# The order of the first loads, useless products at the start, and the first block of the last stage begun on the rounded x

### What does this kernel compute?

```python
# attention: 4 batches, 8 heads, 576 rows, 64 wide; half of the heads see a window of 32,
# the others one of 32 with a stride of 4
scores = where(mask, q @ k.T / 8, -1e9); attn = softmax(scores); x = (attn @ v)   # -> x: 2304 x 512
# mixture of 8 experts, the best 2 of each token
noisy = x @ w_gate + log1p(exp(x @ w_noise)) * noise
top2, weights = best_two(noisy), softmax(best two)
x = sum_k weights[k] * (relu(x @ w1[e_k]) @ w2[e_k])       # w1: 8 x 512 x 1024, w2: 8 x 1024 x 512
# gated feed-forward, width 1536
g = x @ w_gate2
out = (silu(g) * (x @ w_val)) @ w_out
```

### Which lines change?

The loads: the mask is loaded in two parts, the first tile's (a sixth) ahead and the other five behind the first v; the gate weights are asked for after the third tile's k and q, and four tables of the routing after the fourth step's k and q. The first two chunks of the experts' weights are asked for once the second tile's scores are made. The products: TensorE multiplies a tile of ones by itself 12 times ahead of the first scores, 8 times ahead of the second, and 3 times after them. The last stage: for the first group the turned x lies in other banks, and its first block makes all products with the rounded x before those with the rest of x. The store of the last expert tile is issued by SP and no longer by ACT.

```diff
+        dummy = part(CB // 2).bitcast(BF16)
...
+        ps_x2_first = [bank[3][:], wide[1][:, 0, :], wide[1][:, 1, :]]
+
+        def x2_bank(n, k):
+            return ps_x2_first[k] if isinstance(n, int) and n == 0 else ps_x2[k][:]
...
@@ sync @@
+            first_mask = slice(0, PAIRS * P)
+            other_masks = slice(PAIRS * P, TPB * PAIRS * P)
             load_k(0, 0)
             load_q(0, 0)
-            sp.dma_start(masks, cm).then_inc(mask_in, 16)
+            sp.dma_start(masks[:, first_mask], cm[:, first_mask]).then_inc(mask_in, 16)
             load_k(1, 1)
             load_q(1, 1)
             sp.dma_start(cfs[:], cf).then_inc(const_in, 16)
             load_v(0, 0)
-            sp.dma_start(wgate[:], wgn).then_inc(const_in, 16)
+            sp.dma_start(masks[:, other_masks], cm[:, other_masks]).then_inc(masks_in, 16)
             load_v(1, 1)
-            sp.dma_start(cbf[:], cb).then_inc(r_const, 16)
-            sp.dma_start(noise_sb, noise).then_inc(r_const, 16)
-            sp.dma_start(crs, cr).then_inc(r_const, 16)
-            sp.dma_start(chs, ch).then_inc(r_const, 16)
+            def load_routing_tables():
+                sp.dma_start(cbf[:], cb).then_inc(r_const, 16)
+                sp.dma_start(noise_sb, noise).then_inc(r_const, 16)
+                sp.dma_start(crs, cr).then_inc(r_const, 16)
+                sp.dma_start(chs, ch).then_inc(r_const, 16)
...
                     load_k(t + 2, u)
                     load_q(t + 2, u)
+                if isinstance(t, int) and t == 0:
+                    sp.dma_start(wgate[:], wgn).then_inc(gate_in, 16)
+                if isinstance(t, int) and t == first - 1:
+                    load_routing_tables()
...
+            sp.wait_ge(m_ycopied, MT)
+            sp.dma_start(ysort[bass.ds((MT - 1) * P, P), :], y_sb).then_inc(y_out, 16)
@@ tensor @@
+            def keep_warm_first(n):
+                for _ in range(n):
+                    pe.matmul(wide[1][:, 0, 0:CB], dummy[:, 0:P], dummy, start=True, stop=True)
...
+                if isinstance(t, int) and t == 0:
+                    pe.wait_ge(dummy_made, 1)
+                    keep_warm_first(12)
+                if isinstance(t, int) and t == 1:
+                    keep_warm_first(8)
...
                 if isinstance(t, int) and t == 1:
-                    pe.wait_ge(const_in, 32)
+                    keep_warm_first(3)
+                    pe.wait_ge(const_in, 16)
+                if isinstance(t, int) and t == 2:
+                    pe.wait_ge(gate_in, 16)
...
+            def gate_val_first():
+                pe.wait_ge(w_lo, before + 2)
+                pe.wait_ge(f_xhi, GT)
+                for w, dst in enumerate((ps_g[0], ps_v[0])):
+                    for c in range(DC):
+                        a = 2 * CH * w + c * P
+                        pe.matmul(dst[:, 0:GN], wts[:, a:a + P], xin[:, 0, c, :], start=(c == 0), stop=False)
+                        pe.matmul(dst[:, 0:GN], wts[:, a + CH:a + CH + P], xin[:, 0, c, :], start=False, stop=False)
+                pe.wait_ge(f_xlo, GT)
+                for w, dst in enumerate((ps_g[0], ps_v[0])):
+                    for c in range(DC):
+                        a = 2 * CH * w + c * P
+                        mm = pe.matmul(dst[:, 0:GN], wts[:, a:a + P], xin[:, 1, c, :], start=False, stop=(c == DC - 1))
+                mm.then_inc(f_gv, 1)
...
-                gate_val(n, 0, 0)
+                if isinstance(n, int) and n == 0:
+                    gate_val_first()
+                else:
+                    gate_val(n, 0, 0)
@@ vector @@
+                    if isinstance(t, int) and t == 1:
+                        dve.wait_ge(masks_in, 16)
...
+            nc.vector.memset(dummy, 1.0).then_inc(dummy_made, 1)
@@ scalar @@
-                act.wait_ge(m_ycopied, t + 1)
-                act.dma_start(ysort[bass.ds(t * P, P), :], y_sb).then_inc(y_out, 16)
+                if not (isinstance(t, int) and t == MT - 1):
+                    act.wait_ge(m_ycopied, t + 1)
+                    act.dma_start(ysort[bass.ds(t * P, P), :], y_sb).then_inc(y_out, 16)
@@ gpsimd @@
-            pool.wait_ge(qk_in[0], 32)
+            pool.wait_ge(scores, 4)
             for c in range(2):
                 pool.dma_start(stage[c][:], raw(0, c)).then_inc(w_in[c], 16)
-            pool.wait_ge(const_in, 32)
+            pool.wait_ge(const_in, 16)
```

More of the change, by code:

```diff
@@ L126, in build @@
         rinv = sb("rinv", [QT, 2, PAIRS])
-        ARENA = 10500 + TPB * PAIRS * P // 2
+        ARENA = 10628 + TPB * PAIRS * P // 2
         early = ExitStack()
@@ L189, in build @@
         cand_room = part(MT * (E - 1))
-        assert at[0] <= ARENA - 2 * NAT * P - KR - HF // 2 - TT * (E + 32) - TPB * PAIRS * P // 2, at[0]
+        assert at[0] <= ARENA - CB // 2 - 2 * NAT * P - KR - HF // 2 - TT * (E + 32) - TPB * PAIRS * P // 2, at[0]
         at[0] = 0
@@ L234, in build @@
         ps_x2 = [bank[3], bank[0], bank[1]]
+        ps_x2_first = [bank[3][:], wide[1][:, 0, :], wide[1][:, 1, :]]
+        def x2_bank(n, k):
+            return ps_x2_first[k] if isinstance(n, int) and n == 0 else ps_x2[k][:]
         mask_in = sem("mask_in")
         const_in = sem("const_in")
+        gate_in = sem("gate_in")
+        masks_in = sem("masks_in")
+        dummy_made = sem("dummy_made")
         r_const = sem("r_const")
@@ L670, in turn_x2 @@
                 for c in range(DC):
-                    mm = pe.transpose(ps_x2[k][:, c * P:(c + 1) * P].bitcast(F32R), ya_r[k][:, c * P:(c + 1) * P], ident_r[:])
+                    mm = pe.transpose(x2_bank(n, k)[:, c * P:(c + 1) * P].bitcast(F32R), ya_r[k][:, c * P:(c + 1) * P], ident_r[:])
                 mm.then_inc(f_xturned, 1)
@@ L789, in wide_of @@
                 return v.unsqueeze(2).to_broadcast(S3)
-            dve.wait_ge(const_in, 32)
+            dve.wait_ge(const_in, 16)
             nc.vector.tensor_copy(ident_r[:], ident).then_inc(eye_copied, 1)
@@ L928, in rest_x2 @@
                 ks = slice(k * P, (k + 1) * P)
-                nc.vector.tensor_tensor(xin[:, 1, :, ks], ps_x2[k][:, 0:512].rearrange("p (c i) -> p c i", c=DC),
+                nc.vector.tensor_tensor(xin[:, 1, :, ks], x2_bank(n, k)[:, 0:512].rearrange("p (c i) -> p c i", c=DC),
                                         xin[:, 0, :, ks].bitcast(F32), ALU.subtract).then_inc(f_xlo, 1)
@@ L1081, in lead_x2 @@
                 nc.scalar.copy(xin[:, 0, :, k * P:(k + 1) * P],
-                               ps_x2[k][:, 0:512].rearrange("p (c i) -> p c i", c=DC)).then_inc(f_xhi, 1)
+                               x2_bank(n, k)[:, 0:512].rearrange("p (c i) -> p c i", c=DC)).then_inc(f_xhi, 1)
             def sigmoid(n, m, s):
```

### What did one profiled run look like?

How to read it: one execution, slowest core, us unless ns; L and a number is a source line. 1 busy time by engine, 2 the same in 40 slices (tenths; PEclk the granted TensorE clock), 3 DMA queues, 4 the chain that set the end, 5 groups by cost and what they waited for, 6 DMA issues and landing times.

```text
span 1150.0 us, 19490 instructions
## 1 busy us (share of the span) xinstructions
PE 1122.5 (98%) x6422; PEld 977.7 (85%) x6423; DVE 406.4 (35%) x706; ACT 289.4 (25%) x659; POOL 477.7 (42%) x331
## 2 busy tenths in 40 slices
PE   7999799999999999999999989999999999999998
PEld 6899677888888888888888879999999999999997
DVE  5888632222222222222222233432332323323322
ACT  5888111111111111211211222221121211211212
POOL 5875023588939394856958238320010200200000
PEclk9999899999999999999999999999999999999999
DMA  8988149777424343332434314020020200200000
GB/s 271 297 296 269 47 135 297 251 248 245 149 86 130 99 134 94 119 119 91 147 108 137 101 46 129 18 83 1 1 82 0 65 17 0 82 0 0 28 1 28
DMA packets 62881, 127.96 MB, mean 111 GB/s; under 512 B 11104, under 2 KB 22880, under 8 KB 62848
## 3 DMA queue, kind: packets, MB, share of 16 engines
q0 software_dynamic: 18128, 64.42, 18.9%
q1 hardware_dynamic: 32768, 41.34, 10.7%
q10 hardware_dynamic: 11952, 21.76, 5.5%
HBM read 94.16 MB, written 33.33 MB: 111 GB/s over the span
## 4 chain that ended last, share of the span: by engine, by line
PE 93%; DVE 3%; DMA 1%; ACT 1%; SPq 1%; issue 1%; ACTq 0%; DVEq 0%
PE bank L565 14%; PE bank L567 14%; PE bank L566 14%; PE bank L688 4%; PE bank L689 4%; PE bank L690 4%; PE wide L690 4%; PE wide L689 4%; PE wide L688 4%; PE wide L706 3%; PE wide L510 3%; PE wide L708 3%; PE wide L707 3%; PE wide L633 2%; PE bank L473 2%; PE wide L485 1%
## 5 line engine op out<-in xcount | busy, mean ns | idle before, releaser
L1141 POOL TENSOR_TENSOR wts<-stage,cfs 128x1024 fp32r<-128x1024 f32 x82 | 156.1, 1903 | 116.2 <-PE bank L567 106.5
L1143 POOL TENSOR_TENSOR wts<-stage,wts 128x1024 fp32r<-128x1024 f32 x82 | 197.2, 2405 | 6.4
L896 DVE TENSOR_TENSOR hid<-wide,hid 128x512 fp32r<-128x512 f32 x86 | 59.5, 692 | 260.1 <-ACT hid L1044 260.1
L565 PE MATMUL bank<-wts,hid 128*128 x344 | 139.3, 405 | 0.5 <-issue 0.5
L565 PE MATMUL bank<-wts,xin 128*128 x336 | 136.9, 407 | 2.0 <-DVE xin L890 1.5
L1222 POOL DMA_INDIRECT rest<-ysort,posi x36 | 35.0, 971 | 247.4 <-PE bank L671 237.7
L567 PE MATMUL bank<-wts,hid 128*128 x344 | 136.2, 396 | 0.0
L1044 ACT CAST hid<-wide 128x512 fp32r<-128x512 f32 x86 | 50.5, 588 | 337.6 <-PE wide L633 313.9
L566 PE MATMUL bank<-wts,hid 128*128 x344 | 135.2, 393 | 0.0
L567 PE MATMUL bank<-wts,xin 128*128 x336 | 132.4, 394 | 0.0
L566 PE MATMUL bank<-wts,xin 128*128 x336 | 131.7, 392 | 0.0
(11 more groups left out here) (144 smaller groups left out, 1880.3 us busy)
## 6 DMA issues: line engine op xcount, KB each, us to landing
stage<-wexp POOLq DMA_DIRECT2D x64, 512.0 KB, 4.1
ysort<-rest ACTq DMA_DIRECT2D x43, 256.0 KB, 2.0
xsort<-rest SPq DMA_DIRECT2D x40, 256.0 KB, 2.8
rest<-xsort ACTq DMA_DIRECT2D x40, 256.0 KB
stage<-wffn POOLq DMA_DIRECT2D x18, 512.0 KB, 4.1
arena<-vt SPq DMA_DIRECT2D x24, 260.0 KB, 4.7
arena<-kt SPq DMA_DIRECT2D x24, 256.0 KB, 3.7
arena<-qt SPq DMA_DIRECT2D x24, 192.0 KB, 4.7
```

The costliest lines, as they stand in the source:

```text
L565: pe.matmul(dst, lhs[:, 0, c, :], w_hi_at, start=first, stop=False)
L896: nc.vector.tensor_tensor(hT[:, 1, cs, :], wide[0][:, half, :].rearrange("p (c i) -> p c i", c=4), hT[:, 0, cs, :].bitcast(F32), ALU.subtr ...
L1141: nc.gpsimd.tensor_tensor(hi, stage[u][:], cvec(K_ONE, 1).to_broadcast([P, CH]), ALU.mult).then_inc(w_hi, 1)
L1143: nc.gpsimd.tensor_tensor(lo, stage[u][:], hi.bitcast(F32), ALU.subtract).then_inc(w_lo, 1)
```

### What were the times without the change?

| | |
|---|---|
| time, median of 3 runs (lowest to highest) | 1155.69 us (1155.17 to 1168.97) |
| the profiled execution: time, span | 1151.83 us, 1150.0 us |
| busy: TensorE, weight load | 1122.5 us (98%), 977.7 us (85%) |
| busy: DVE, ACT, POOL | 406.4 us (35%), 289.4 us (25%), 477.7 us (42%) |
| DMA | 127.96 MB, 111 GB/s over the span |
| share of TensorE in the chain that ended last | 93% |

### What was expected?

TensorE, busy 98% of the span, was taken to bound the kernel. Gains of 5 us at the start and 1.4 and 1 us in the last stage sum to 7.4 us, giving 1148.5 us, range 1144 to 1154.

### Faster or slower?

Run time went down by 0.6%.

| | median | kernel before | ratio, 95% interval |
|---|---|---|---|
| the changed kernel | 1146.07 us (1143.95 to 1151.5, 12 runs) | 1154.86 us (12 runs) | 0.994 [0.9926, 0.9954] |
| its profiled execution: time, span | 1144.09 us, 1142.3 us | 1151.83 us, 1150.0 us | |

The profiled spans differ by 7.7 us. Busy time is hardly changed: TensorE 1120.1 us (98%), weight load 974.9 (85%), DVE 405.6, ACT 289.4, POOL 477.0; DMA moved 127.97 MB. What shrank is the time in which TensorE had nothing to do (27.5 us of the span before, 22.2 us after, with the useless products counted as work) and the time in which it worked at half clock; the timelines show where.

What follows compares the result with a forecast made beforehand.

Steps and rivals of the forecast that it cites:

- 5 at the start: Start of attention: with earlier masking and a faster clock, the third tile's scores come about 5 us earlier.
- 1.4 from a shorter wait: Start of the last stage: rounded x complete at 681.34 us and ACT's idle 0.41 us gone, so TensorE starts 1.4 us earlier.
- 1 from faster products in the last stage: Last stage, behind the first product's wait: the earlier start may spare part of the 0.52 us products, about 1 us.
- The mechanism: Start: masking follows the scores at about 6 us, turning waits for exponentials, useless products bring the faster clock from about 8 us.
- masking: Start, DVE's first tile: with only that tile's mask loaded ahead, masking comes 1.4 to 2 us earlier.
- second scores: Start, TensorE's scores of the second tile: 1 us shorter.
- turning: Start, TensorE's turning of the probabilities: a gain of 0.7 us.
- products with V: Start, TensorE's products of the probabilities with V: a gain of 1.2 us.
- TensorE has no slack afterwards, so this stays: After the third tile's scores: TensorE has no spare time, so the start's gain of about 5 us lasts.
- deferred weights and tables coming back as waits: Slower case, attention where DMA is busy 91%: deferred weights (1.05 MB) and tables (0.3 MB) cost 4.6 us as waits.

### Why was the prediction right, and where its terms were off?

I had forecast 1148.5 us, 7.4 us less: 5 at the start, 1.4 from a shorter wait and 1 from faster products in the last stage. Measured were 1146.07 us against 1154.86, a ratio of 0.994 [0.9926, 0.9954], 6.9 us by the ratio; the two profiled spans differ by 7.7 us.

**The main cause.** The time came out of two places where TensorE was idle or at half clock. By the two profiles attention's last scores come 4.07 us earlier (106.73 for 110.80 us). The last stage gains 1.46 us because its first product waits 1.25 us for the rounded x in place of 2.71 us for the rest of it, and 1.4 us because products behind it stay at 0.34 us each, where ten of them had taken 0.52 us. That is 6.9 us. The other 0.8 us lie between, in the routing and the experts, which the change does not touch; that stretch took from 567.0 to 571.0 us in the ten profiles, so 0.8 us is within its spread. The last stage's share was confirmed by itself: alone in the kernel before it gave a ratio of 0.9973 [0.9956, 0.9991], 3.1 us, and from the turning of x to the end all six profiles with it took 468.4 to 468.6 us, the three with the old last stage 471.4 to 471.6.

**Where luck helped.** The sum came close because its errors cancel: the start gave 0.9 us less than its 5, the slow stretch 0.4 us more than its 1, and 0.8 us came from a stretch that no term named.

**The wait and the clock of the last stage.** The wait was sized right (1.4 forecast, 1.46 measured); the order of the products made 0.95 us of it, the banks and the store 0.5. I had allowed about 1 us for a part of the slow stretch; all of it went, 1.4 us. With only the old order of the products put back the wait was 2.20 us and the stretch returned; with the whole stage put back it was 2.70 us, and the stretch returned too. At 1.25 us it stayed away, with the old start and with the new.

**The start.** The mechanism held: masking at 5.91 us, released by the scores; second scores, turning and products with V at the fast pace. The term of 5 us was too large: the third tile's scores came 3.73 us earlier in the first profile, the fourth's 4.45. Its parts as I had named them add up to only 4.3 to 4.9 us, and they measured 4.0: masking 1.45 us earlier (1.4 to 2 forecast), second scores 0.9 us shorter (1), turning 0.44 (0.7), products with V 1.25 (1.2). What I had left out was that the other five masks, asked for behind the first v, are now what the second tile waits for: DVE 1.82 us, TensorE 0.45 us. With the masks of two tiles loaded ahead that wait was gone, and the third scores came at 12.38 us, where the changed kernel on the same chip had 13.67; its median was 1143.77 us for 1145.56, which is not clear of the noise.

**The step that failed: "TensorE has no slack afterwards, so this stays".** It does not always stay. On one chip the changed kernel was no faster than the last stage alone (0.997 and 0.9973), and in its profile the granted clock fell to half at about 13.6 us and again at about 34 us, each time behind a wait (0.87 us for DVE's masking, 1.2 us for q); its last scores came at 110.78 us, where the kernel before had 110.80. Six of its twelve executions there had a granted clock of 0.984 to 0.988 over the whole and took 1151.17 to 1156.3 us, the six others 0.992 to 0.995 and 1142.94 to 1149.14 us. In the first measurement and on a third chip the ratios were 0.994 and 0.9945. With the last stage put back, the start alone came to 0.9989 [0.9967, 1.001]. So the start is worth about 4 us where the clock holds (last scores at 106.73 to 106.97 us in three profiles), and nothing or a loss where it falls (110.78 us, and 117.28 us in the kernel with only the order put back, whose clock stayed at half from about 15.6 to 39.5 us). What makes the clock fall was not settled: the wait for the masks came before two of the falls, but a wait of 1.24 us in another execution was followed by none, and with two masks ahead long executions were as frequent (two of twelve) as without.

**The two halves of the start.** Useless products alone in the kernel before gave 1.0008 [0.9987, 1.0029]: in the profile, of a long execution, the clock rose by 5.81 us, then TensorE idled 2.96 us for the late mask, and the second scores took 2.03 us as ever. The new loads without useless products, with the changed last stage, gave 0.9969; in that profile 2.6 us were left of the start at the last tile, 1.5 less than with the useless products. In time the loads alone are not shown to give anything, as the last stage by itself came to 0.9973.

**The way to a slower time.** I had named deferred weights and tables coming back as waits, for about 1157.5 us. DMA was indeed busier in attention (0.96 for 0.91 between 28 and 60 us), and TensorE lost 0.9 us around a store of x; the 4.6 us that I had put on it did not come in the first profile.

### What carries over to other kernels?

Look at what an idle stretch does to the products behind it: here waits of 2.2 to 2.7 us cost another 1.2 to 1.8 us of slow products, so the 0.95 us that a reordering took off the wait brought about twice as much. Useless products raised the clock here, but behind a wait of 2.96 us it was lost again, so the order of the loads comes first, and what is moved back in the queue can become the next tile's wait. Judge such a change on several executions, and check in more than one profile whether an early gain is still there at the end of the stage.

### What was not expected of the hardware?

The clock can stay at half while TensorE is recorded busy without a pause: in one execution (the changed kernel with the old order of the first block) TensorE was busy 20 of 20 us between 16 and 36 us, about a quarter of it with turnings, and the granted clock read 0.50, the lower of its two levels (1.2 of 2.4 GHz), until about 39.5 us. The products bear it out: sixteen of them took 2.02 us there and 1.12 us later. The Trainium skill, "TensorE: Matmul & The Clock Gate", section "What's actually happening", says that the half rate is the state of rest and that activity lifts it. The 228 ns of the first useless products and the 131 ns of the later ones agree with both parts; the 20 us do not agree with the second. The same page, section "HAM oscillation — how this bites in real kernels", tells of waits for loads that send the clock back inside a kernel. The falls at about 13.6 and 34 us agree with it in kind; but the page's waits are longer than the work between them, and here they were 0.87 and 1.2 us.

The clock column reads 1.00 at the very start of a profile, also where products take twice their later time: in the kernel before it says 1.00 between 16 and 20 us, while the sixteen products at 16.32 us took 2.02 us. There the length of a known product tells the clock better.
